# Moving three chains of small VectorE operations and one clear in a fused attention, expert and feed-forward kernel

## The diff under test

Four things move. `row_tables` comes directly behind `expert_order`, ahead of one hidden split and one weight split. The clear of the second expert's possibly empty rows moves from between its first and second load to ahead of the wait for all scatters. `gates_out` and `order_tokens` move from the end of head 2 to between its hidden splits 5 and 6. `overflow_tables` moves from the end of head 3 to between the hidden splits 1 and 2 of head 5, and TensorE's wait for it moves from head 5 to head 6. No operation is added or removed.

```diff
@@ SyncE: load_second_head
                 for t, m in enumerate(row_tiles(HEADS[1])):
                     if t == 1:
-                        fill = sp.value_load(t_fill[0:1, 1:2], min_val=0, max_val=E * CAP)
-                        clear_rows(sp, fill, 2, MAYBE_EMPTY)
                         sp.wait_ge(zeros_done, 32)
@@ SyncE: before the loop over the heads
             sp.wait_ge(tables_ready, 2)
+            fill = sp.value_load(t_fill[0:1, 1:2], min_val=0, max_val=E * CAP)
+            clear_rows(sp, fill, 2, MAYBE_EMPTY)
             sp.wait_ge(scattered, 32 * NT)
             load_part((3,), second, PART2)
             load_second_head()
@@ VectorE
             expert_order()
+            row_tables()
             up_early(5)
             split_first(6)
-            row_tables()
             up_early(6)
@@ VectorE
             def do_head(p):
                 for i in range(KF):
                     up_split(head, units_before(p) + i, HEADS[p], i)
+                    if p == 2 and i == 5:
+                        gates_out()
+                        order_tokens()
+                    if p == 5 and i == 1:
+                        overflow_tables()
                 if p + 1 < E:
                     turned_head(p + 1)
-                if p == 2:
-                    gates_out()
-                    order_tokens()
-                if p == 3:
-                    overflow_tables()
                 if p in PAIRED:
                     y_sum(p, HEADS[p] % P)
@@ TensorE
             for p in range(1, E - 1):
-                if p == LONG:
+                if p == E - 2:
                     pe.wait_ge(tables_ready, 4)
                     steps = overflow_steps(pe)
```

## What the kernel has to compute

```python
def _attn_ref(q, k, v):                       # B, H, S, D = 2, 8, 768, 64
    k_sum = k.reshape(B, H, nb, 32, D).max(axis=3)
    v_sum = v.reshape(B, H, nb, 32, D).mean(axis=3)
    scores_l = scale * q @ k^T                # kept where |i - j| < 16
    scores_s = scale * q @ k_sum^T + log(32)
    a = softmax(concat(scores_l, scores_s))
    return a @ concat(v, v_sum)

def _moe_ref(x, w_gate, w_noise, noise, w1, w2):   # N, D, E, F = 1536, 512, 8, 1024
    noisy_logits = x @ w_gate + log1p(exp(x @ w_noise)) * noise
    top2 = the two largest per token; top2_w = their softmax
    for e in range(E):
        for k in range(2):
            mask = top2[:, k] == e
            h = np.maximum(x[mask] @ w1[e], 0.0)
            out[mask] += top2_w[mask, k, None] * (h @ w2[e])
    return out

def _moe2_ref(x, w_in, w_out, s, b):               # 512 -> 2048 -> 512
    r = np.maximum(x @ w_in, 0.0)
    return (s * (r * r) + b) @ w_out
```

## Baseline

| | us |
|---|---|
| median of 3 runs (lowest, highest) | 674.47 (672.29, 676.26) |
| the profiled execution's own time | 676.18 |
| its span | 674.5 |
| TensorE matmul busy | 657.4 (97%) |
| TensorE weight load busy | 549.1 (81%) |
| POOL busy | 308.6 (46%) |
| VectorE busy | 272.1 (40%) |
| ScalarE busy | 209.6 (31%) |

### Its profile

How to read it: one execution, slowest core, us unless ns; L and a number is a source line. 1 busy time by engine, 2 the same in 40 slices (tenths; PEclk the granted TensorE clock), 3 DMA queues, 4 the chain that set the end, 5 groups by cost and what they waited for, 6 DMA issues and landing times.

```text
span 674.5 us, 10280 instructions
## 1 busy us (share of the span) xinstructions
PE 657.4 (97%) x3949; PEld 549.1 (81%) x3949; DVE 272.1 (40%) x607; ACT 209.6 (31%) x488; POOL 308.6 (46%) x278
## 2 busy tenths in 40 slices
PE   7999999999999799999999999999999999999998
PEld 3575779788888798989898988888888888888886
DVE  6677687311215517112212266672324235052230
ACT  2766873312212112121212123232233213241131
POOL 1546535979579983889898516001040020200000
PEclk9999899999999899999999999999999999999999
DMA  9998224999979893948997989802030020100001
GB/s 250 279 284 285 111 100 180 339 346 339 404 283 357 304 329 110 389 175 300 329 331 258 334 336 325 280 0 63 1 124 1 0 63 1 63 1 0 1 0 63
DMA packets 54312, 130.48 MB, mean 193 GB/s; under 512 B 6918, under 2 KB 10246, under 8 KB 54262
## 3 DMA queue, kind: packets, MB, share of 16 engines
q0 software_dynamic: 29616, 82.62, 35.0%
q1 hardware_dynamic: 24646, 47.18, 21.5%
HBM read 104.10 MB, written 24.89 MB: 191 GB/s over the span
## 4 chain that ended last, share of the span: by engine, by line
PE 90%; DVE 4%; DMA 3%; issue 1%; ACT 1%; POOL 0%; SPq 0%; ACTq 0%
PE ps L407 25%; PE ps L408 25%; PE ps L409 25%; PE ps L1639 2%; DMA xb<-x_sorted 2%; PE ps L1781 2%; PE ps L1667 2%; PE ps L1715 2%; PE ps L1690 2%; DVE gap L1411 1%; PE ps L1653 1%; PE ps L1634 1%; PE ps L1732 1%; PE ps L1806 1%; PE ps L1807 1%
## 5 line engine op out<-in xcount | busy, mean ns | idle before, releaser
L593 POOL TENSOR_TENSOR w_lo<-w_raw,w_hi 128x1024 fp32r<-128x1024 f32 x48 | 115.2, 2454 | 18.6 <-DMA w_hi<-in_w_pieces_dram 17.7
L1561 DVE SCALAR_TENSOR_TENSOR sqr<-relu,sbb 128x512 f32<-128x512 f32 x48 | 36.1, 753 | 113.0 <-ACT relu L977 112.3
L407 PE MATMUL ps<-x_hi,w_hi 128*128 128x448 f32 (+6 forms) x224 | 77.8, 348 | 3.7 <-DVE h_lo L1117 3.7
L802 ACT ACTIVATE h_hi<-ps 128x448 fp32r<-128x448 f32 (+6 forms) x56 | 28.3, 505 | 167.0 <-PE ps L409 167.0
L408 PE MATMUL ps<-x_lo,w_hi 128*128 128x448 f32 (+6 forms) x224 | 77.4, 346 | 0.0
L409 PE MATMUL ps<-x_hi,w_lo 128*128 128x448 f32 (+6 forms) x224 | 77.3, 345 | 0.0
L408 PE MATMUL ps<-y_lo,w_hi 128*128 128x512 f32 (+1 forms) x200 | 76.1, 381 | 0.0
L407 PE MATMUL ps<-y_hi,w_hi 128*128 128x512 f32 (+1 forms) x200 | 76.1, 381 | 0.0
L409 PE MATMUL ps<-y_hi,w_lo 128*128 128x512 f32 (+1 forms) x200 | 76.1, 381 | 0.0
L407 PE MATMUL ps<-w_hi,g_hi 128*128 128x512 f32 x192 | 75.5, 393 | 0.0
L409 PE MATMUL ps<-w_hi,g_lo 128*128 128x512 f32 x192 | 74.8, 390 | 0.0
(11 more groups left out here) (263 smaller groups left out, 1211.4 us busy)
## 6 DMA issues: line engine op xcount, KB each, us to landing
w_raw<-in_w_pieces_dram POOLq DMA_DIRECT2D x56, 512.0 KB, 13.3
w_hi<-in_w_pieces_dram POOLq DMA_DIRECT2D x56, 512.0 KB, 14.1
xb<-x_sorted SPq DMA_DIRECT2D x22, 256.0 KB, 6.7
y_sorted<-ysb SPq DMA_DIRECT2D x22, 256.0 KB, 2.1
x_sorted<-zrow SPq DMA_DIRECT2D x6, 896.0 KB, 12.2
w_raw<-in_w_pieces_dram SPq DMA_DIRECT2D x8, 512.0 KB, 6.9
w_hi<-in_w_in_dram POOLq DMA_DIRECT2D x8, 512.0 KB, 7.5
w_raw<-in_w_in_dram SPq DMA_DIRECT2D x8, 512.0 KB, 8.2
```

The lines of the kernel that those rows point to most:

```text
L407: pe.matmul(acc, l_hi, r_hi, start=start, stop=False, skip_group_check=True)
L593: pool.tensor_tensor(piece(w_lo, slot, k), piece(w_raw, slot, k), piece(w_hi, slot, k).bitcast(F32), ALU.subtract).then_inc(pieces_split, 1)
L802: act.activation(hi[:, i // FT % 2, i % FT, 0:rows], ps[:, i % FT, 0:rows], ACT.Relu).then_inc(sg.hhi_ready, 1)
L1561: dve.scalar_tensor_tensor(out=sqr[:, :], in0=relu[:, i % 2, :], scalar=sbb[:, 0:1], in1=relu[:, i % 2, :], op0=ALU.mult, op1=ALU.mult).th ...
```

## On the chip

New time over old: 1.0162, so slower.

| | before | after |
|---|---|---|
| median, us | 675.37 (4 runs, 672.29 to 676.76) | 686.33 (4 runs, 678.92 to 688.89) |
| ratio after to before | | 1.0162, 95% interval 1.0108 to 1.0216 |
| the profiled execution's own time, its span, us | 676.18, 674.5 | 688.89, 687.2 |
| TensorE matmul busy, us | 657.4 | 657.7 |
| VectorE busy, us | 272.1 | 287.1 |

A forecast was written before the change was run, and what follows sets the result against it. The prediction took the kernel as bound by TensorE, busy for 97% of the span. Its terms, -6.0 us of waits and slow clock removed, +0.6 for the clear and +2.9 for the overflow chain, gave -2.5, so 672.0 us, range 669.5 to 677.2.

The forecast's parts named there:

- the held gate operation: End of head 2: moving the chain removes TensorE's 3.39 us wait behind L1411 and 1.5 us of slow clock, 4.9 us.
- 0.3 us behind the old overflow tables: End of head 3: TensorE's wait of 0.3 us behind the overflow tables goes when they move.
- 0.8 us for the second expert's rows: At 129.8 us: the wait for these rows, whose loads stood behind a clear issued at 117.05, goes, 0.8 us.
- the sum: All terms together: -6.0 + 0.6 + 2.9 = -2.5 us, so 672.0 us.
- the gate chain fits ahead of POOL's splits: Behind split 5 of the third expert: starts about 199.1, needs some 3.4 us, while POOL issues requests until 203.6.
- 0.6 us lost: First expert's last rows: their load now stands behind the earlier clear, an estimated cost of 0.6 us.
- a cast at the end of this chain: Head 5, L1447 at about 317.2: held until 321.47, TensorE waits some 6.5 us, 8 with the clock; 4 in 10.
- the term: Head 5, overflow chain not held: split 2 ends at 317.96, TensorE wants it at 316.11, a wait of 1.85 us.
- some 0.75 us: Head 5: a short fall of the clock behind the overflow chain's wait, part of its cost of about 2.9 us.
- The slow side: Head 5: with the overflow chain's cast held the kernel takes about 677 us; 4 in 10 for the hold.

## Looking back

### Why the prediction of 672.0 us was wrong

**The main cause.** Small VectorE operations were held by POOL's weight splits, and TensorE waited for what stood behind them. In the profiled execution of the changed kernel a copy of 12 values per partition took 19.12 us, until POOL's eight splits in a row were over, and TensorE waited 11.49 us in head 2; a product of two small tables and a cast were held 3.10 and 2.27 us in head 5, and TensorE waited 7.12 us. With POOL made to wait until each chain was done, and everything else as changed, the kernel took 669.96 us in place of 686.33, and 0.6% less than the kernel before beside it.

**The waits that should go did go.** The prediction took away 3.4 us of wait and 1.5 us of slow clock behind the held gate operation, 0.3 us behind the old overflow tables and 0.8 us for the second expert's rows. None of these waits is in the trace after. With all holds by splits prevented the kernel took 669.96 us, 3.6 us under the kernel before that ran beside it (673.53 us), where the sum had 2.5 us. But the wait at the gate didn't need the gate chain's move: with the clear and the row tables alone it went too.

**The step that failed: the gate chain fits ahead of POOL's splits.** The prediction put the chain (the gates and the order of the tokens) behind split 5 of the third expert, to start at about 199.1 us "while POOL issues requests until 203.6", and so let it run without a hold. It took the instants of two engines from one trace and treated the gap between them as a fact of the program. From the start of that hidden split 5 to POOL's first split of the fourth expert's pieces it was 5.2 us in that trace; without a hold the chain is done 3.6 us behind that start (195.44 to 199.08 in the run in which POOL waits), and so it seemed to fit. (The chain's own 3.4 us were fair: the rows named for them give 2.8 us, and without a hold it took 3.05.) In one trace each of six kernels with the clear in its old place this gap was 5.2, 5.7, 4.2, 3.2, 5.5 and 4.6 us, and of five with the clear ahead of the wait for the scatters 1.4, 1.4, 4.6, 3.0 and 3.6 us. In three more with the clear moved POOL was made to wait for the chain, and would have been ready after 2.6, 3.2 and 2.5 us: too soon each time. POOL's time depends on when its weight pieces land (in the trace before its splits of the third expert waited 0.2 to 2.3 us each for one), and that drifts. On average the gap is 2 us shorter with the clear moved. With the gate chain alone moved, the kernel took 671.23 us once and 682 to 685 us three times; with the clear and the row tables put back in the changed kernel, 680 us twice and 689 and 692 us. So both the move of the clear and luck of the execution decide, and a single trace with a gap of 5.2 us couldn't show it.

**The clear's side effect was not seen.** The prediction priced the earlier clear as 0.8 us won and 0.6 us lost. Moved with the row tables and nothing else it gave 668.15 us, a gain of 0.9%. In its trace POOL's splits of the second expert ran nearly back to back, so that its later splits too came sooner against TensorE, and the gate operation at its old place was held 4.80 us and no longer 8.74 us. The same shift narrows the window into which the change puts the gate chain. The row tables alone gave 675.11 us, no difference; the clear was never moved without them. What part of the 2 us comes from which transfer wasn't separated; six and eight traces are few, and the two groups overlap.

**The overflow chain: the right mechanism, given too small a chance.** The prediction named a cast at the end of this chain (the overflow tables, now between two hidden splits of head 5) that could be held, gave it 4 in 10 and priced it at 8 us with the clock. The chain was held in all five profiled executions that had the chain in head 5 and no wait of POOL for it; TensorE's wait there was 4.2 to 9.8 us. In two of the five it was the cast that was held, in four (one with both) an operation with two SBUF sources ahead of it. Moved alone the chain gave 682.44 us, with all four runs within 3.3 us. The 0.7 us between the cast (about 317.2 us) and POOL's split was already the wrong way round in the prediction's own numbers: the split, at 316.51 us, came first. And the chain had more points at which to be caught than the cast. Without a hold by a split the term was right: 2.13 us of wait against 1.85 us forecast, and the granted clock stayed at 1.00 behind it, where some 0.75 us had been added for it.

**The two together.** The slow side was priced at 677 us, since only the hold in head 5 was thought of. Both, with their clock, cost an estimated 22.5 us: behind the two waits TensorE ran with a granted clock of 0.52 and 0.57, close to the lower of its two levels (1.2 and 2.4 GHz), for 3.5 and 5.1 us.

**Which operations are held.** In the middle of POOL's splits a reciprocal and a reduce took 0.22 and 0.17 us, while an operation with two SBUF sources behind them took 8.58 us; a copy from SBUF to SBUF took 19.12 us in another trace. The Trainium skill, "SBUF — State Buffer", section "SBUF: two separate sides", has VectorE and GpSimd share one pair of ports as an exclusive lock, which a VectorE operation takes in a two-port mode, or with two SBUF inputs against a GpSimd operation that reads SBUF. The traces agree with that, as far as they go: that the copy ran in a two-port mode none shows. The Trainium skill's page lets whichever starts first have the pair for one whole instruction; here a VectorE operation that began 0.4 us before the first split by the records waited for eight of them, and the measurement decides.

**The faster version.** The clear and the row tables alone moved, 668.15 us (ratio 0.991), beat both kernels. So did the same with the gate chain moved too, either two hidden splits earlier than in the change (667.9 us) or to the change's place with POOL made to wait for it (668.04 us); in all three the overflow tables stay at the end of head 3. These three can't be told apart, so the gate chain's move gains nothing once the clear has moved.

### What to carry to other kernels

A gap between two engines that no semaphore orders is not a place to put work: before moving a chain into it, look at how much the gap varies over several traces, and what in the same change moves the other engine. If a chain must not meet another engine's operations, order them with a wait; a wait of 1.3 us on POOL took the place of one of 11.5 us on TensorE here. And price a held small operation by the whole train of operations that holds it, not by one of them.

### What was not expected of the hardware

- VectorE's held operation didn't get in between two of POOL's splits of 2.4 us where they stood in a row: it was held for all of eight (19.12, 19.35 and 19.44 us in three traces). Where POOL waited for a piece between two splits it was let go (2.27 and 3.10 us, with gaps of 0.79 and 0.68 us). A very small gap was enough once: with the overflow tables alone moved, an operation was let go at 314.94 us between two splits whose rows show no idle time, only that the second began 2.51 us after the first, where in rows of eight it is 2.35.
- A hold begins before POOL's split does by the records: three held operations began at 195.38, 198.21 and 310.83 us, POOL's first split at 195.74, 198.81 and 312.30, and an operation of 0.2 us would have been done by then. POOL was issuing its last requests in that time, and records of POOL are rough, so what begins the hold is open. The window is thus 0.2 to 1.3 us shorter than the rows make it look.
- A wait of 2.13 us of TensorE left its granted clock at 1.00 in the window behind it, one of 3.39 us had 0.57 over the 3.5 us behind it.
